# Attention by two blocks at a time in front of a two-layer network, on one core

### What does this kernel compute?

```python
for t in range(S):                                   # S = 768
    state = alpha[:, :, t, :, None] * state + np.einsum('bhd,bhe->bhde', k[:, :, t], v[:, :, t])
    y[:, :, t] = np.einsum('bhd,bhde->bhe', q[:, :, t], state)
x = y.transpose(0, 2, 1, 3).reshape(B * S, H * D)    # 3072 x 384
h = x @ w_in                                         # 384 x 2048
g = np.where(h >= 1, h, np.where(h <= -1, 0, (h + 1) ** 2 / 4))
x = g @ w_out
h = x @ moe2_w_in
out = np.maximum(0.01 * h, h) @ moe2_w_out
```

### What was edited?

The schedule of attention inside the first layer is rearranged. From block 4 on, two blocks are handled together: scores of both before step 5 of a part, both turned after step 6's product up, state increments and outputs of both before step 7. For this the results of a pair go to four banks, the three of `att` and the third of `acc`, and `down` packs its three outputs into the first one and a half banks of `acc`. Loads, scans, scalings, masks and copies follow. In the prologue, the state increment of block 0 goes ahead of block 1, eight transposes follow it, the outputs of block 1 precede its state increment, and half of block 1's scaling of q goes to VectorE.

The core of the diff (the loads, the matching changes of ScalarE's copies and GpSimd's order are cut):

```diff
+        spare = [att[:, 0, :], att[:, 1, :], att[:, 2, :], acc[:, 2, :]]
+        down_out = acc.rearrange("p k t -> p (k t)")[:, 0:KD * PT]
+        def turn_bank(n):
+            return bank(n, 2) if n < B else spare[2 + n % 2]
+        def score_bank(n, hd):
+            return bank(n, hd) if n < B else spare[2 * (n % 2) + hd]
+        def kv_bank(n):
+            at = (n % 2) * PAIRS * HEADW if n >= B else 0
+            return (bank(n, 2) if n < B else spare[0])[:, at:at + PAIRS * HEADW]
+        def mix_bank(n):
+            return bank(n, 0) if n < B else spare[1 + n % 2]
...
             for G in range(LAYER):                       # GpSimd
-                n = G // 4 + 2
-                if n + 1 < BLOCKS:
-                    if G % 4 == 1 and n + 1 >= B:
+                part, j = divmod(G, STEPS)
+                n = 2 * part + 2
+                if G == 4:
+                    gain_step(3)
+                if part and n < BLOCKS:
+                    if j == 0:
+                        decay_step(n)
+                    if j == 1:
+                        gain_step(n)
+                    if j == 3:
                         decay_step(n + 1)
-                    if G == 4:
-                        gain_step(n)
-                    if G % 4 == 2 and G > 2:
+                    if j == 4:
                         gain_step(n + 1)
...
+            dve.wait_ge(g_scanned, 2)                    # VectorE
+            second_gain_step()
             dve.wait_ge(pool_consts, 5)
             mask_step(0)
             mask_step(1)
...
+                if paired:
+                    if j == 0:
+                        scan_h(n)
+                    if j == 1:
+                        scan_g(n)
+                    if j == 2:
                         kh_step(n)
-                    gate_step(G)
-                    if 2 < n and n + 1 < BLOCKS:
                         scan_h(n + 1)
+                    if j == 4:
+                        kh_step(n + 1)
+                    if j == 5:
                         mask_step(n)
+                        mask_step(n + 1)
+                    if j == 7:
+                        x_step(n)
+                        x_step(n + 1)
+                gate_step(G)
...
             turn(0)                                      # TensorE
             scores(0)
+            kv(0)
+            for i in range(8):
+                nc.tensor.transpose(hid[:, 1, 0:P], ident[:], ident[:])
             turn(1)
             scores(1)
-            kv(0)
             mix(0)
+            mix(1)
             kv(1)
-            mix(1)
             for G in range(LAYER):
-                n = G // 4 + 2
-                if n < BLOCKS:
-                    if G == 2 or G % 4 == 1 and n > 2:
+                part, j = divmod(G, STEPS)
+                n = 2 * part + 2
+                if G in (2, 5):
+                    scores(2 + G // 4)
+                if G in (3, 7):
+                    kv(2 + G // 4)
+                    mix(2 + G // 4)
+                if part and n < BLOCKS:
+                    if j == 5:
                         scores(n)
-                    if G % 4 == 3:
+                        scores(n + 1)
+                    if j == 7:
                         if n < LAST:
                             kv(n)
+                            kv(n + 1)
                         mix(n)
+                        mix(n + 1)
                 up(G)
-                if G == 1 or G % 4 == 0 and 2 < n < LAST:
+                if G in (1, 4):
+                    turn(2 + G // 4)
+                if part and j == 6 and n < LAST:
                     turn(n)
+                    turn(n + 1)
                 if LAG <= G < LAYER - 1:
                     down(G - LAG)
```

More of the change, by code:

```diff
@@ L186, in build @@
         kh_ready, qg_ready, dec_ready = sem("kh_ready"), sem("qg_ready"), sem("dec_ready")
+        second_gain = sem("second_gain")
         k_turned, kn_ready, scored = sem("k_turned"), sem("kn_ready"), sem("scored")
@@ L349, in _ @@
                         load_weight(m)
[L350 to L357, removed]
+                part, j = divmod(G, STEPS)
+                if part == 0:
+                    n = 4 + j // 4
+                    if j % 4 == 1:
+                        load_k(n)
+                    if j == 2:
+                        load_alpha(n + 1)
+                    if j % 4 == 3:
+                        load_q(n)
+                        load_v(n)
+                else:
+                    for n in (2 * part + 4, 2 * part + 5):
+                        if n < BLOCKS:
+                            if j == 4:
+                                load_alpha(n)
+                            if j == 6:
+                                load_k(n)
+                            if j == 7:
+                                load_q(n)
+                                load_v(n)
                 if G % STEPS == 2 and G > STEPS:
@@ L397, in gain_step @@
                 pool.wait_ge(q_loaded[n % 2], 16 * (n // 2 + 1))
-                nc.gpsimd.tensor_tensor(by_pair(q_in(n)), by_pair(q_in(n)), by_pair(g_t[:, 0:SPAN])[:, :, 1:RUN],
-                                        ALU.mult).then_inc(qg_ready, 1)
+                pairs = slice(0, 2 if n == 1 else PAIRS)
+                nc.gpsimd.tensor_tensor(by_pair(q_in(n))[:, pairs], by_pair(q_in(n))[:, pairs],
+                                        by_pair(g_t[:, 0:SPAN])[:, pairs, 1:RUN], ALU.mult).then_inc(qg_ready, 1)
             def decay_step(n):
@@ L499, in k_step @@
                     act.wait_ge(kv_done, n - 1)
-                nc.scalar.activation(k_n[:, n % 2, :], bank(n, 2), ACT.Copy).then_inc(kn_ready, 1)
+                nc.scalar.activation(k_n[:, n % 2, :], turn_bank(n), ACT.Copy).then_inc(kn_ready, 1)
             def first_state_step(n):
@@ L504, in first_state_step @@
                 new = state[:, n]
-                kv = bank(n, 2)[:, 0:PAIRS * HEADW].rearrange("d (g e) -> d g e", g=PAIRS)
+                kv = kv_bank(n).rearrange("d (g e) -> d g e", g=PAIRS)
                 nc.scalar.activation(new[0:HALF, :, 0:32], kv[0:HALF, :, 0:32], ACT.Copy).then_inc(state_added, 1)
@@ L515, in x_step @@
                 nc.scalar.activation(x_hi[:, part % 2, :, (n % 2) * P:(n % 2 + 1) * P],
-                                     bank(n, 0)[:, 0:KD * P].rearrange("p (k t) -> p k t", k=KD),
+                                     mix_bank(n)[:, 0:KD * P].rearrange("p (k t) -> p k t", k=KD),
                                      ACT.Copy).then_inc(x_hi_ready, 1)
@@ L522, in out_step @@
                     act.wait_ge(x2_stored[part % 2], 16 * (part // 2))
-                nc.scalar.activation(o_sb[:, part % 2, :, :], acc[:, :, 0:PT], ACT.Copy).then_inc(out_copied, 1)
+                nc.scalar.activation(o_sb[:, part % 2].rearrange("p k t -> p (k t)"), down_out,
+                                     ACT.Copy).then_inc(out_copied, 1)
             def comb_hi_step(i):
@@ L636, in _ @@
             split_hi(act, 0)
+            first_state_step(0)
             k_step(1)
             split_hi(act, 1)
-            first_state_step(0)
             x_step(0)
-            first_state_step(1)
             x_step(1)
             split_hi(act, 2)
+            first_state_step(1)
             for G in range(LAYER):
                 part, j = divmod(G, STEPS)
-                n = G // 4 + 2
+                n = 2 * part + 2
                 if G:
                     hi_step(G - 1)
-                if G % 4 == 3 and n < BLOCKS:
+                if G in (3, 7):
+                    x_step(2 + G // 4)
+                if part and j == 7 and n < BLOCKS:
                     x_step(n)
+                    x_step(n + 1)
                 if j == 2 and part:
                     out_step(part - 1)
+                if part and j == 6 and n < LAST:
+                    k_step(n)
+                    k_step(n + 1)
                 v_step(G)
-                if G == 1 or G % 4 == 0 and 2 < n < LAST:
-                    k_step(n)
+                if G in (1, 4):
+                    k_step(2 + G // 4)
                 if G < 6:
@@ L704, in kh_step, with second_gain_step @@
                                         by_pair(h_t[:, 1:SPAN + 1])[:, :, 1:RUN], ALU.mult).then_inc(kh_ready, 1)
+            def second_gain_step():
+                dve.wait_ge(q_loaded[1], 16)
+                pairs = slice(2, PAIRS)
+                nc.vector.tensor_tensor(by_pair(q_in(1))[:, pairs], by_pair(q_in(1))[:, pairs],
+                                        by_pair(g_t[:, 0:SPAN])[:, pairs, 1:RUN], ALU.mult).then_inc(second_gain, 1)
             def mask_step(n):
@@ L710, in mask_step @@
                 for hd in range(2):
-                    nc.vector.tensor_tensor(by_pair(score[:, n % 2, hd, :]), by_pair(bank(n, hd)),
+                    nc.vector.tensor_tensor(by_pair(score[:, n % 2, hd, :]), by_pair(score_bank(n, hd)),
```

(74 more changed lines are left out.)

### What did one profiled run look like?

One profiled execution on the slowest core, in us unless ns is written; L12 is line 12 of the kernel. 1 busy time (PEld: TensorE's weight loads), 2 busy tenths in 40 slices (PEclk: granted clock), 3 DMA queues, 4 the chain that ended last, 5 costly groups with the idle time before them and its releaser, 6 DMA issues.

```text
span 868.6 us, 21868 instructions
## 1 busy us (share of the span) xinstructions
PE 853.9 (98%) x9000; PEld 839.0 (97%) x9000; DVE 604.6 (70%) x1010; ACT 434.5 (50%) x790; POOL 291.9 (34%) x263
## 2 busy tenths in 40 slices
PE   7799999999999999999999999999999999999998
PEld 6799999999999999999999999999999999999997
DVE  6976666666666666665553468788788777787865
ACT  3543343333333343443233467667666666676664
POOL 4874555555555555555342420000000000000000
PEclk8989999999999999999999999999999999999999
DMA  8633333433344444433131596554554555544531
GB/s 289 200 108 105 122 141 122 152 124 142 122 146 142 172 142 158 148 115 122 37 129 38 180 412 246 200 201 164 201 197 164 172 189 196 196 164 165 200 110 37
DMA packets 33507, 138.31 MB, mean 159 GB/s; under 512 B 3712, under 2 KB 3840, under 8 KB 24192
## 3 DMA queue, kind: packets, MB, share of 16 engines
q1 hardware_dynamic: 25200, 70.59, 23.5%
q0 software_dynamic: 8064, 66.06, 21.6%
q10 hardware_dynamic: 144, 0.26, 0.1%
HBM read 108.59 MB, written 28.31 MB: 158 GB/s over the span
## 4 chain that ended last, share of the span: by engine, by line
PE 95%; DVE 3%; issue 1%; ACT 0%; DVEq 0%
PE hid L980 23%; PE acc L991 22%; PE att L1020 21%; PE acc L1020 11%; PE hid L1020 9%; PE att L1172 4%; PE att L1148 3%; PE att L1159 1%; PE att L1135 1%; DVE w L751 1%; DVE att_all L684 0%; DVE hid L741 0%; DVE att_all L703 0%; PE acc L1148 0%; DVE att_all L711 0%
## 5 line engine op out<-in xcount | busy, mean ns | idle before, releaser
L980 PE MATMUL hid<-x_all,w 128*128 128x256 f32 x1728 | 217.1, 280 | 2.2 <-DVE x_all L734 1.3
L414 POOL TENSOR_TENSOR g_all<-act_all,g_all 128x512 fp32r<-128x512 f32 x96 | 145.2, 1513 | 217.6 <-ACT g_all L494 217.6
L991 PE MATMUL acc<-g_all,w 128*128 128x256 f32 x1728 | 215.8, 279 | 0.0
L980 PEld LDWEIGHTS hid<-x_all,w 128*128 128x128 f32 x1728 | 203.8, 188 | 9.5 <-issue 6.9
L991 PEld LDWEIGHTS acc<-g_all,w 128*128 128x128 f32 x1728 | 205.5, 189 | 0.0
L741 DVE TENSOR_TENSOR hid<-hid,act_all 128x512 f32<-128x512 f32 x96 | 67.0, 698 | 152.8 <-ACT act_all L487 152.7
L1020 PE MATMUL att<-xm_all,wi_ab 128*128 128x256 f32 x1056 | 145.6, 276 | 0.0
L487 ACT ACTIVATE act_all<-hid,half_bias 128x512 f32<-128x512 f32 x96 | 66.1, 688 | 155.4 <-PE hid L980 155.4
L1020 PEld LDWEIGHTS att<-xm_all,wi_ab 128*128 128x128 f32 x1056 | 131.6, 188 | 0.0
L494 ACT ACTIVATE g_all<-act_all 128x512 fp32r<-128x512 f32 x96 | 60.7, 632 | 105.9 <-DVE act_all L746 105.9
L549 ACT ACTIVATE g_in_all<-g_in_all 128x256 f32<-128x256 f32 x144 | 60.2, 418 | 82.9 <-DVE g_in_all L894 54.1
(11 more groups left out here) (106 smaller groups left out, 1136.6 us busy)
## 6 DMA issues: line engine op xcount, KB each, us to landing
wi_ab<-mixed_weights POOLq DMA_DIRECT2D x32, 1152.0 KB, 5.5
mixed_weights<-raw_all SPq DMA_DIRECT2D x16, 1152.0 KB, 6.1
wi_c<-mixed_weights POOLq DMA_DIRECT2D x16, 1152.0 KB, 5.5
raw_all<-w_dram SPq DMA_DIRECT2D x32, 384.0 KB, 5.8
att_all<-alpha_dram SPq DMA_DIRECT2D x24, 258.5 KB, 3.0
att_all<-k_dram SPq DMA_DIRECT2D x24, 256.0 KB, 2.6
att_all<-q_dram SPq DMA_DIRECT2D x24, 256.0 KB, 4.0
att_all<-v_dram SPq DMA_DIRECT2D x24, 256.0 KB, 4.2
```

What stands on the lines that cost most here:

```text
L414: nc.gpsimd.tensor_tensor(g_lo[:, G % GB, :], g_f[:, G % 2, :], g_hi[:, G % GB, :].bitcast(F32), ALU.subtract).then_inc(g_lo_ready, 1)
L980: last = nc.tensor.matmul(hid[:, G % 2, sub * PT:(sub + 1) * PT], wt[:, f, sub * P:(sub + 1) * P], x[:, part % 2, f, :], start=(f == 0 and ...
L991: last = nc.tensor.matmul(acc[:, o, 0:PT], wt[:, sub, o * P:(o + 1) * P], g[:, G % GB, sub * PT:(sub + 1) * PT], start=(j == 0 and sub == ...
```

### How long did it take before?

| | |
|---|---|
| time, median of 3 (lowest to highest) | 868.41 us (867.42 to 868.99) |
| profiled execution: its own time, its span | 870.28 us, 868.6 us |
| TensorE matmuls, busy | 853.9 us (98%) |
| VectorE, busy | 604.6 us (70%) |
| ScalarE, busy | 434.5 us (50%) |
| GpSimd, busy | 291.9 us (34%) |
| chain that ended last, TensorE's share | 95% |

### What was expected?

TensorE was taken to bound the kernel. From 868.4 us, 4 us for seams and 2 us for the prologue were subtracted, with no new wait expected, giving 862.4 us; range 856.5 to 867.5 us.

### What happened to the run time?

Run time stayed within half a per cent, up by 0.43%.

The changed kernel is slower: the median of 21 executions is 874.17 us (868.41 to 889.59) against 868.58 us (867.35 to 871.07), and the ratio of comparable executions is 1.0043 (95% interval 1.0032 to 1.0055), so about 872.3 us, 3.7 us more. The traced execution took 885.70 us, one of seven of 21 (885 to 890 us) which the ratio leaves out; its extra lies behind the first layer, so the account of the change is read from the first 500 us of this trace.

The account below looks back on a forecast made before the run.

Parts of the forecast that it names:

- TensorE bounds the kernel: Whole kernel: TensorE is busy for 853.9 of 868.6 us and, behind the first 45 us, never waits long enough to show.
- The seams: Between attention and the layer's products: from the fifth block on, shared visits save 0.22 us for 20 blocks, counted 4 us.
- The prologue: Start of the kernel: outputs come some 2 to 3 us sooner, part swallowed by the wait for VectorE, counted 2 us.
- I expect no new wait: Pairs bunch four mask and two gain products, hidden behind four to six us of other TensorE work; no added time.
- The strongest way to slower: Pairs' second scores wait for GpSimd's gain product, 0.8 us in ten pairs; without prologue gain near 872 us; slower 0.11.

### Why was the prediction wrong?

The prediction was 862.4 us, faster, by 4 us from shorter seams between attention and the layer's products and 2 us from the prologue; the kernel took about 872.3 us by the ratio of 1.0043, slower than before.

The main cause: the small matmuls of two blocks in a row, with the loads of k and 1.5 MB of weights' transfers let go at the same moment, ran TensorE out of instructions. The instructions come in transfers of 256; the one that the burst needed started about 4 us late, and TensorE stood still at the first record of that piece, up to 1.7 us behind a pair (5.7 us in six pairs of one trace, taking 113 ns from each distance), about as much as the 5.9 us that the pairs save without them. Beside the stops, 1,542 of the first layer's matmuls instead of 156 went at about 117.8 ns instead of 113.3 ns. With the transfers of weights moved ahead of the loads of k, which cost or gave nothing without pairs (868.97 against 869.11 us), the stops went, 524 matmuls were left at the longer spacing, and the kernel took 861.52 us. With the transfers left as they were and the instruction stream shifted by 448 records instead, the stops went too, 520 were left, and it took 859.81 us. The two losses account for the difference: 5.7 us of stops and (1,542 - 524) times 4.5 ns, 4.6 us, make 10.3 us; the first layer, from the scores of block 3 on, differs by 10.5 us (455.16 against 444.67 us), the times by about 10.8. That the late instructions cause the stops is shown by these two runs, which removed them in different ways. The longer spacing fell with the stops both times, but what sets it is not shown.

The steps of the prediction, one by one:

- TensorE bounds the kernel: right. It is busy for 98% of the span before and after.
- The seams: two blocks to a visit were to save 0.22 us a block, counted as 4 us. Right in kind, and counted too small: with the transfers of weights moved, where the stream did not run dry, the stretch from the scores of block 3 to the second layer fell from 450.57 to 444.67 us, by 5.9 us. That this kernel's 861.52 us lies near the forecast is in part luck: more came from the seams than was counted, and less from the prologue.
- The prologue: the outputs were to come 2 to 3 us sooner, counted as 2 us at the end. The changed prologue alone gave 0.66 us. The rows that carried this term came from an execution with a low granted clock (0.992), and the 2.08 us for the scores of block 1 were that clock (1.16 us at the full one, in the trace after); executions of the same kernel with 0.997 had a span 3 us shorter. It was the term most over-sized, but it did not set the direction.
- "I expect no new wait" from handling two blocks in a bunch: this step failed, since the wait for instructions was new, 5.7 us in six pairs. The check went through the engines (four mask products and two gain products in a bunch, against four to six us of TensorE's work), and there it holds: in the trace the scores of two blocks take 1.98 to 2.14 us in a row, no more than twice 1.09, so GpSimd's gain product was in time. What was not asked is how fast TensorE eats its own instruction stream, and what else the DMA engines carry at that moment. The loads moved with the pairs; that part of the diff was read as following along.
- The strongest way to slower named the gain product, at 872 us. The time was about that by chance, since the cause was another: behind the prologue no wait for GpSimd shows in the changed kernel's trace.

One thing stays open: why a visit ends at one spacing or the other. That it is not crowding at that time is shown: from 126.0 to 131.7 us the changed kernel's steps took 2.12 to 2.13 us while the DMA engines' share was 0.00. In both kernels without stops behind the pairs, every visit for scores or outputs in the eight pairs that have state increments ended at 113.3 ns, and only the one step behind each turning went at the longer spacing. But a stop does not set it: in the first trace of the changed kernel five of its six stops were followed by steps at 113.3 ns, and some 1,300 of the 1,542 matmuls stand in stretches without a stop, 213 of them ahead of the first one. From the outputs of the ninth pair to those of the tenth, the kernels without stops went at the longer spacing too. What it can cost shows behind the first layer: in both traces of the changed kernel the last visit to attention ended at the longer spacing, and the whole second layer kept it, 383.8 us instead of 369.5 us; in the traces of all other kernels here the last visit ended at 113.3 ns and so did the second layer go.

### What carries over to other kernels?

Bunching short matmuls saves seams, but it also spends instructions some five times as fast as long ones do (here 352 in 4.1 us against 36 in 2.04 us); count the instructions in the bunch against the lead with which they are fetched, and see that no bulk transfer is let go just ahead of it. An idle time of TensorE that the profile puts down to "issue" and that returns at a fixed distance in instructions is the sign; moving a transfer by one step, or even shifting the stream with idle-time work, is the cheap cure. And before a few microseconds are read from the first part of a trace, compare its granted clock with those of the other executions.

### What did the runs show of the hardware?

- TensorE's instructions came in transfers of 16,384 bytes, 256 records each. Refills started at the earliest some 290 records before the stream was dry, took 0.9 to 1.9 us, and work resumed 1.2 to 1.5 us after the landing. Beside bulk transfers they started up to 5.8 us late, which was felt only in a burst: in the kernel before, one started 4.46 us late without a stop. The Trainium skill, "Runtime: NRT & Kernel Launch", section "Instruction fetch mechanics", holds that the fetch is hidden by the pace of issue; here the measurement decides, 1.7 us were not hidden.
- The same stream of 128x256 matmuls with weight loads has two spacings, 113.3 and 117.8 ns, at full granted clock (1.00 in the windows). Either mostly lasts from one visit to other work until the next (213 of 215 matmuls at the longer one from 55.9 to 81.3 us of the changed kernel), and where no visit follows, to the end of the kernel.
- A product on fp32 tiles counted as two matmuls a call: 112 calls in the form of the state increment gave 224, and the eight of a block's scores 16. A product on the layer's fp32r tiles counted as one: the 18 calls of a step gave 18.
